# The softmax chain of a tile placed within three chunks of the next tile

### What is the reference?

```python
# 1. gated linear attention, (B, H, S, D) = (4, 8, 768, 48)
for t in range(S):
    state = f[:, :, t, :, None] * state + einsum('bhd,bhe->bhde', k[:, :, t], v[:, :, t])
    y[:, :, t] = einsum('bhd,bhde->bhe', q[:, :, t], state)
# x: (3072, 384)
# 2. mixture of E = 4 experts, F = 1024, p = normalised domain_probs
for e in range(E):
    out += p[:, e:e + 1] * (maximum(x @ w1[e], 0) @ w2[e])
x = out
# 3. soft mixture, 8 experts x 4 slots = 32 slots
logits = x @ phi
d = softmax(logits, over the 3072 tokens)   # dispatch
c = softmax(logits, over the 32 slots)      # combine
slot_input = d.T @ x
slot_out = per expert: maximum(slot_input @ w1, 0) @ w2
result = c @ slot_out
```

### What does the change do?

The steps a to d1 of a tile move to earlier places in the list. Before, a stood in chunk 2 of the next tile, b in chunk 3, c in chunk 4, d0 in chunk 5 and d1 in chunk 6. After, a and b stand in chunk 2, c and d0 in chunk 3 and d1 in chunk 4; between c and d0 lies one group of three hidden matmuls. The last tile's chain, emitted behind its own chunks, is as before.

```diff
     for kk in range(3):
         steps.append(("H", n, kk))
+        if kk == 0 and n % CHUNKS == 2 and n >= 10:
+            steps.append(("a", n // CHUNKS - 1, None))
         if kk == 1 and n % CHUNKS == 2 and n >= 10:
-            steps.append(("a", n // CHUNKS - 1, None))
+            steps.append(("b", n // CHUNKS - 1, None))
         if kk == 0 and n % CHUNKS == 3 and n >= 11:
-            steps.append(("b", n // CHUNKS - 1, None))
-        if kk == 0 and n % CHUNKS == 4 and n >= 12:
             steps.append(("c", n // CHUNKS - 1, None))
-        if kk == 0 and n % CHUNKS in (5, 6) and n >= 13:
-            steps.append(("d", n // CHUNKS - 1, n % CHUNKS - 5))
+        if kk == 1 and n % CHUNKS in (3, 4) and n >= 11:
+            steps.append(("d", n // CHUNKS - 1, n % CHUNKS - 3))
```

### Where does the old version spend its time?

How to read it: one execution, slowest core, us unless ns; L and a number is a source line. 1 busy time by engine, 2 the same in 40 slices (tenths; PEclk the granted TensorE clock), 3 DMA queues, 4 the chain that set the end, 5 groups by cost and what they waited for, 6 DMA issues and landing times.

```text
span 893.6 us, 17304 instructions
## 1 busy us (share of the span) xinstructions
PE 832.3 (93%) x7079; PEld 613.8 (69%) x7079; DVE 370.8 (41%) x793; ACT 261.5 (29%) x539; POOL 88.1 (10%) x91
## 2 busy tenths in 40 slices
PE   7675999999999999999999999999999999999863
PEld 5564777777787777778777777777777777775422
DVE  5252544444444444444544454444433334333203
ACT  4253642322332333232323222322222212221003
POOL 2112741001010101010101010100000000001000
PEclk9788899999999999999999999999999999999798
DMA  9975500203002300320030203020006000039896
GB/s 156 295 202 132 160 15 1 55 20 62 1 22 54 61 1 8 60 56 13 8 60 17 52 2 68 8 48 1 14 8 219 1 1 1 1 113 410 296 381 215
DMA packets 135591, 73.65 MB, mean 82 GB/s; under 512 B 106832, under 2 KB 129360, under 8 KB 135504
## 3 DMA queue, kind: packets, MB, share of 16 engines
q1 hardware_dynamic: 132208, 71.73, 28.4%
q10 hardware_dynamic: 3296, 0.74, 0.4%
HBM read 63.01 MB, written 4.72 MB: 76 GB/s over the span
## 4 chain that ended last, share of the span: by engine, by line
PE 85%; SPq 6%; DMA 3%; DVE 2%; issue 1%; ACT 1%; DVEq 0%; ACTq 0%
PE ph L1683 12%; PE ph L1685 10%; PE ph L1684 10%; PE ph L1692 6%; PE po L1704 6%; PE po L1683 6%; PE po L1725 5%; PE po L1685 5%; PE po L1684 5%; PE po L1692 3%; PE pair L1599 3%; PE pc L1627 2%; DMA v<-in_moe_w_dram 2%; PE pc L1633 2%; SPq L745 2%; PE pair L1581 1%
## 5 line engine op out<-in xcount | busy, mean ns | idle before, releaser
L1052 ACT ACTIVATE fT<-ph 128x512 f32<-128x512 f32 x128 | 76.5, 597 | 326.4 <-PE ph L1692 326.4
L1683 PE MATMUL ph<-w_hi,x_hi 128*128 128x512 f32 x384 | 168.2, 438 | 0.0
L1685 PE MATMUL ph<-w_lo,x_hi 128*128 128x512 f32 x384 | 151.4, 394 | 0.0
L1684 PE MATMUL ph<-w_hi,x_lo 128*128 128x512 f32 x384 | 150.9, 393 | 0.0
L1332 DVE TENSOR_SCALAR h_tok<-ph,pn 128x512 f32<-128x512 f32 x128 | 96.0, 750 | 87.0 <-PE ph L1685 86.2
L1683 PEld LDWEIGHTS ph<-w_hi,x_hi 128*128 128x128 f32 x384 | 72.4, 189 | 47.1 <-issue 36.9
L1683 PE MATMUL po<-w_hi,x_hi 128*128 128x512 f32 x192 | 84.4, 440 | 0.0
L1685 PEld LDWEIGHTS ph<-w_lo,x_hi 128*128 128x128 f32 x384 | 72.3, 188 | 16.7
L1332 DVE TENSOR_SCALAR h_tok<-po,pn 128x512 f32<-128x512 f32 x64 | 48.0, 751 | 80.9 <-PE po L1685 80.9
L1684 PEld LDWEIGHTS ph<-w_hi,x_lo 128*128 128x128 f32 x384 | 72.9, 190 | 8.6
L1052 ACT ACTIVATE fT<-po 128x512 f32<-128x512 f32 x64 | 38.2, 597 | 133.8 <-PE po L1692 133.8
(11 more groups left out here) (278 smaller groups left out, 1057.0 us busy)
## 6 DMA issues: line engine op xcount, KB each, us to landing
v<-in_moe_w_dram SPq DMA_DIRECT2D x16, 1536.0 KB, 11.2
w_raw<-in_moe_w_dram SPq DMA_DIRECT2D x4, 1536.0 KB, 9.4
w_raw<-in_moe_w_dram SPq DMA_DIRECT2D x8, 768.0 KB, 6.9
w<-in_moe_w_dram SPq DMA_DIRECT2D x4, 1536.0 KB, 9.5
q_in<-in_q_dram SPq DMA_DIRECT2D x48, 96.0 KB, 2.7
v_in<-in_v_dram SPq DMA_DIRECT2D x48, 96.0 KB, 2.6
k_in<-in_k_dram SPq DMA_DIRECT2D x47, 96.0 KB, 2.6
f_in<-in_f_logit_dram SPq DMA_DIRECT2D x43, 96.0 KB, 2.6
```

The lines of the kernel that those rows point to most:

```text
L1052: a.activation(fT[n % F_RING][:].rearrange("p j t -> p (j t)"), h_bank[n % 3][:], ACT.Copy).then_inc(f_taken, 1)
L1683: t.matmul(bank, xh, w_hi[c][:, kk, :], start=(kk == 0), stop=False)
L1684: t.matmul(bank, xl, w_hi[c][:, kk, :], start=False, stop=False)
L1685: mm = t.matmul(bank, xh, w_lo[c][:, kk, :], start=False, stop=(kk == KT - 1))
```

### How fast was the old version?

| what | value |
|---|---|
| median of 3 runs | 895.8 us (891.54 to 896.38) |
| profiled execution, its own time | 895.36 us |
| its span in the profile | 893.6 us |
| TensorE matmuls | 832.3 us busy, 93% |
| VectorE | 370.8 us busy, 41% |
| ScalarE | 261.5 us busy, 29% |
| mean granted TensorE clock | 0.968 of full speed |

### What did the forecast say?

The prediction took TensorE to bound the kernel where the change acts. Five tiles at 1.0 us and six at 0.7 us gave 9.2 us, lowered to 8 us on top of 896 us: 904 us, range 898 to 909.

### Did it help?

New time over old: 1.0125, so slower.

| | before | after |
|---|---|---|
| median | 896.05 us (4 runs) | 906.42 us (904.27 to 907.56, 4 runs) |
| ratio of the times | 1 | 1.0125 (95% interval 1.0087 to 1.0162) |
| profiled execution, its own time | 895.36 us | 906.22 us |
| span in the profile | 893.6 us | 904.5 us |
| mean granted TensorE clock | 0.968 | 0.967 |

What follows compares the result with a forecast made beforehand.

Steps and rivals of the forecast that it cites:

- TensorE has no slack: Where the change acts: TensorE is busy 93% of the span, so nearly any new wait is added to the end.
- No old wait stands at the moved steps that could be won: On TensorE at the moved steps: waits for the d_tok copy add up to 0.9 us in the whole run.
- Nothing is won by the earlier steps: At the moved steps: no instruction added or removed, no old wait to win; faster by over 0.5% given 0.02.
- The closeness is free where VectorE is idle: Where VectorE is idle: the copy, at 581.99 to 582.18, ends before the first slot product is due at 582.48.
- Five tiles behind the log sums: Third chunk after log sums: the copy waits behind VectorE's multiplication of qd; five tiles at 1.0 us each.
- The quieter place: Third chunk after log sums, at 624.60 in the kernel before: a loss of about 0.6 us claimed.
- Six tiles behind attention products: Third chunk after attention products: the copy waits behind VectorE's masked and state updates; six tiles at 0.7 us each.
- Twelve tiles nearly free: The remaining moved tiles, counted from the order of the steps: twelve with nearly no loss.
- The deduction from 9.2 to 8 us: Over all tiles: weight-load restarts add a little, luckier VectorE work takes a little away, so 8 us.

### Why was the prediction right?

The prediction was 904 us (898 to 909), slower; measured were 906.4 us against 896.05 us. The main cause of the 10.4 us: the d_tok copy (0.19 us) stands in VectorE's in-order stream behind attention work, and the first slot product, now only three hidden matmuls behind the transposition that feeds the copy, makes TensorE wait for it. TensorE's wait for d_tok rose from 0.3 to 10.5 us.

Two terms used below: a place is the chunk of a tile in which the transposition and the first slot product now stand, 23 in all. An excess gap is the time from the start of the last hidden matmul to the start of the slot product, less the 0.33 us that it takes when nothing is waited for.

- **TensorE has no slack, so a new wait is added to the end.** This held: the excess gaps sum to 11.1 us, and in the profiled executions the stretch with all moved steps grew by 10.9 us, as the whole span did. With one more group of three matmuls ahead of the first slot product the gaps sum to 3.3 us and the kernel took 3.1 us more than before.
- **No old wait stands at the moved steps that could be won.** Nearly: one wait of 0.25 us, of a second slot product for the accumulator, was gone.
- **Nothing is won by the earlier steps.** This held, and nothing is lost by them either: with only the slot products put back and the first three steps of the chain left early, the kernel took 894.1 us against 895.3 us, a ratio of 1.0004 (0.9984 to 1.0024).
- **The closeness is free where VectorE is idle.** This held: ten of 23 tiles have no excess gap, and with the same closeness one chunk later, where VectorE was free for the copy in 22 of 23 tiles, the kernel took 895.75 us against 895.33 us.
- **Five tiles behind the log sums (TensorE's running sums of the gates, after which VectorE scales k and q into kd and qd), 1.0 us each.** The count was right and the size too low: 1.15 us each, 5.7 us in place of 5.0. The 1.0 was the middle of 1.4 us at one such place and 0.6 us at a quieter one, and both were off. The quieter place (its rows stand below this list) comes behind the last log sums of the run, when ScalarE has no gates left to prepare. At all five moved places ScalarE had such a gate (f_in, 0.68 us) ahead of kd, so that VectorE waited 1.11 us in place of 0.54, and the multiplication of qd took 0.75 us in place of 0.35. GpSimdE was adding sums at the same time there, and at the quieter place it was not; whether that made the multiplication long was not tested. The 0.6 does not come out of its rows either: a copy behind the multiplication of qd would be 0.4 us late there. And 1.4 us was too much: the first slot product was reckoned due 0.23 us behind the last hidden matmul, when the transposition ahead of the group and the 0.33 us that a slot product takes to follow a hidden matmul put it about 0.2 us later. One value too high and one too low gave a mean near the truth; that it came so near is luck.
- **Six tiles behind attention products, 0.7 us each.** Right in number and near in sum: three of 1.00 and three of 0.55 us, 4.6 us in place of 4.2. The place that was read, with two rows of state work behind the mask, was of the cheaper sort; every second one has a third ahead of the copy (0.43 us at 554.30).
- **Twelve tiles nearly free.** Ten were. Two stood beside the early steps of the combine softmax, work that the prediction did not look at, and lost 0.66 and 0.12 us.
- **The deduction from 9.2 to 8 us** for tiles with luckier VectorE work was wrong in sign. Without it the forecast would have been 905 us. Within a sort of place the gaps agree to 0.01 us, so no tile fell luckier than another of its sort.

The quieter place, in the kernel before:

```profile
625.22 0.35 DVE L1189 TENSOR_REDUCE top<-kd 32x1 f32<-32x192 f32 x1 [0.54 <-ACT kd L994]
...
625.88 0.35 DVE L1201 TENSOR_TENSOR qd<-qd,q_in 128x192 f32<-128x192 f32 x1
```

That it is order in VectorE's queue, and not TensorE's order or a conflict over banks, was shown by changing VectorE's order alone at the five tiles behind the log sums: the time between the last hidden matmul and the slot product fell there from 1.47 to 0.33 us, and the kernel from 1.25% to 0.57% above the kernel before (899.2 us against 895.3 us). For the other eight places, 5.4 us together, the same cause is read from their rows, where VectorE goes from other work to the copy without idle time; their order was not changed. The Trainium skill, page "PSUM — Partial Sum Buffer", section "Engine vs sequencer instructions", says that the queues of ScalarE, VectorE and GpSimdE are strict FIFO. By that rule a ready copy cannot pass an instruction that still waits, and the traces agree: the changed kernel's copy, whose transposition started at 585.71, began at 587.52, behind a reduction that itself waited for ScalarE until 586.19.

### What carries over to other kernels?

When a step that one engine feeds to another and gets back is moved closer to its consumer, compare the distance with the longest stretch of other work that can stand ahead of it in the middle engine's queue at each place where it occurs, not with the step's own 0.19 us. Here VectorE, 41% busy, began a 0.19 us copy 1.81 us after the transposition that feeds it, in place of 0.31 us. Two repairs were measured: leave the consumer where it was, two chunks behind (894.1 us against 895.3 us), or set the small urgent instruction ahead of the large ones in the middle engine's own stream, which brought the excess gap to nothing at the five places where it was done.

A second lesson is in counting: list the places by what precedes them in the order of the steps, read one trace interval for each kind, and multiply. Pick the place for each kind at the very step that moves, and include rare kinds. Of the 1.9 us between the 9.2 us that were added up and the 11.1 us measured, 0.8 us was a kind that was not looked at, and the rest came of places that were not like the ones read.

### What did the runs show of the hardware?

The round trip from TensorE through VectorE and back is short and steady when VectorE is free: at every moved tile 0.30 to 0.31 us from the transposition's start to the copy's start (at the last tile, where TensorE had itself been idle, 0.36 to 0.51 us), and where TensorE waited, 0.23 to 0.25 us from the copy's start to the slot product's start, the copy taking 0.19 us of it. So the whole trip took about 0.55 us, less than the 0.69 us of three pipelined 512-column matmuls.

A slot product follows a hidden matmul 0.32 to 0.33 us behind it, where hidden matmuls of one group follow each other in 0.23 us. The idle time of the weight load ahead of it is listed in the changed kernel as a wait for d_tok (0.36 us at 681.35) even in tiles where PE had no idle time at all. Read the PE rows, not the PEld rows, for what such a wait costs: PEld showed 20.2 us on d_tok, PE 10.5 us, and the kernel lost 10.4 us.
